# Expert weights loaded later, a rank sum in another PSUM bank, and more filler turns on TensorE

## What was changed

The first expert's pieces are issued one pair later each, its last between two stores of x. Of the second expert, two pieces go between stores of x, and the other six behind the arrival of the last pair's block means; the wait for the last pair's values ahead of two pieces goes. The noise is loaded behind those means and ahead of the six pieces, and no longer in the first pair. GpSimd's splits move one pair back in the same way. The rank sum goes to another PSUM bank, and its wait for ScalarE's third copy out of the old one goes. TensorE makes 22 filler turns in place of 8 ahead of the first tile's x, and 8 new ones behind it.

```diff
-        rank_bank = p01[:, 0:NT * E]
+        rank_bank = p23[:, BANK + P:BANK + P + NT * E]
...
-        PIECES_BESIDE = [((0, 0), (0, 1)), ((0, 2),), ((0, 3),), ((0, 4),), ((0, 5), (0, 6)), ((0, 7),), (), ()]
-        PIECES_BEHIND_V = (3, 4)
-        PIECES_BETWEEN_STORES = (0, 1, 2)
-        PIECES_BEHIND_MEANS = (5, 6, 7)
+        PIECES_BESIDE = [(), ((0, 0), (0, 1)), ((0, 2), (0, 3)), ((0, 4),), ((0, 5),), ((0, 6),), (), ()]
+        PIECES_BETWEEN_STORES = ((0, 7), (1, 4), (1, 0))
+        PIECES_BEHIND_MEANS = (1, 3, 2, 5, 6, 7)
...
-            last_slot = (PAIRS - 1) % VBUF
-            last_v = 16 * ((PAIRS - 1) // VBUF + 1) + (32 if last_slot < 2 else 0)
...
-                if n == 0:
-                    sp.dma_start(noise_sb[:], noise.rearrange("(t p) e -> p t e", p=P)).then_inc(noise_loaded, 16)
-                if n == PAIRS - 3:
-                    sp.wait_ge(v_loaded[(PAIRS - 1) % VBUF], last_v)
-                    for c in PIECES_BEHIND_V:
-                        load_piece(1, c)
                 if n >= 1 and n % 2 == 0:
                     for g in range(GROUPS):
                         store_x(n - 1, g)
                         if n == PAIRS - 2:
-                            load_piece(1, PIECES_BETWEEN_STORES[g])
+                            load_piece(*PIECES_BETWEEN_STORES[g])
             sp.wait_ge(means_loaded[(PAIRS - 1) % VBUF], 16 * MEAN_LOADS * ((PAIRS + 1) // VBUF))
+            sp.dma_start(noise_sb[:], noise.rearrange("(t p) e -> p t e", p=P)).then_inc(noise_loaded, 16)
             for c in PIECES_BEHIND_MEANS:
                 load_piece(1, c)
...
-            pieces_between = [(), (0,), (1,), (2,), (3,), (4, 5), (6,), (7,)]
+            pieces_between = [(), (), (0,), (1,), (2,), (3, 4), (5,), (6, 7)]
...
-            pe.wait_ge(second_lo, 3)
             nc.tensor.matmul(rank_bank, before[:], r_sc[:, 8, :], start=True, stop=False)
...
             second_low_part(5)
-            keep_warm(8, p01[:, BANK:BANK + P])
+            keep_warm(22, p01[:, BANK:BANK + P])
...
                 turn_x(t, half, uses)
+                if age == 0:
+                    keep_warm(8, p01[:, BANK:BANK + P])
```

## What the kernel has to compute

```python
x = attention(q, k, v)            # 2 x 8 heads, 768 positions, head size 64
# each query sees the keys less than 16 positions away, and for each block of 32 keys
# the maximum of its keys (score + log 32) with the mean of its values
x = x.reshape(1536, 512)
# mixture of experts: 8 experts, 512 -> 1024 -> 512, two for each token
noisy = x @ w_gate + log1p(exp(x @ w_noise)) * noise
top2 = the two largest of noisy; weights = softmax over them
x = sum over top2 of weight * (relu(x @ w1[e]) @ w2[e])
# dense layer: 512 -> 2048 -> 512
h = x @ w_in
out = max(0.01 * h, h) @ w_out
```

## Where the time went without the edit

| | |
|---|---|
| time, median of 3 runs | 781.47 us (779.7 to 783.51) |
| the profiled execution's own time | 787.29 us |
| its span | 785.7 us |
| TensorE matmul busy (PE) | 754.9 us, 96% of the span |
| GpSimd busy (POOL) | 368.6 us, 47% |
| VectorE busy (DVE) | 262.0 us, 33% |
| ScalarE busy (ACT) | 230.0 us, 29% |
| DMA | 97.74 MB, mean 124 GB/s |

### One profiled run, no edit

How to read it: one execution, slowest core, us unless ns; L and a number is a source line. 1 busy time by engine, 2 the same in 40 slices (tenths; PEclk the granted TensorE clock), 3 DMA queues, 4 the chain that set the end, 5 groups by cost and what they waited for, 6 DMA issues and landing times.

```text
span 785.7 us, 13043 instructions
## 1 busy us (share of the span) xinstructions
PE 754.9 (96%) x4475; PEld 618.3 (79%) x4476; DVE 262.0 (33%) x457; ACT 230.0 (29%) x384; POOL 368.6 (47%) x313
## 2 busy tenths in 40 slices
PE   7888795999999999999999999999999999999998
PEld 6666554888888888888888888888888888888886
DVE  2788672212212122121221222245433334332223
ACT  2677662222121221212212122144222222222212
POOL 5388725579787788848388861910010001000000
PEclk7999999999999999999999999999999999999999
DMA  9989746983544626243453621352011101010001
GB/s 180 199 188 226 250 158 188 343 285 122 180 153 109 224 84 223 86 155 120 137 183 118 216 80 48 113 203 79 28 54 28 54 0 53 0 54 0 1 1 53
DMA packets 77041, 97.74 MB, mean 124 GB/s; under 512 B 45768, under 2 KB 49008, under 8 KB 76976
## 3 DMA queue, kind: packets, MB, share of 16 engines
q1 hardware_dynamic: 58832, 45.52, 20.8%
q0 software_dynamic: 12464, 43.79, 17.4%
q10 hardware_dynamic: 5712, 7.99, 2.7%
HBM read 75.43 MB, written 23.59 MB: 126 GB/s over the span
## 4 chain that ended last, share of the span: by engine, by line
PE 90%; DMA 3%; DVE 2%; issue 2%; ACT 2%; POOL 0%; ACTq 0%; SPq 0%; POOLq 0%; DVEq 0%
PE p L1435 43%; PE p L1538 6%; PE p L1540 6%; PE p L1539 6%; PE p L1553 5%; PE p L1555 5%; PE p L1554 5%; PE p L1427 4%; DMA v_win<-in_v 2%; PE p L1422 2%; PE p L1389 1%; PE p L1246 1%; ACT scores L674 1%; PE p L1267 1%; DVE scores L884 1%
## 5 line engine op out<-in xcount | busy, mean ns | idle before, releaser
L573 POOL TENSOR_TENSOR w_lo<-stage,w_hi 128x1024 fp32r<-128x1024 f32 x56 | 134.1, 2395 | 4.7
L1435 PE MATMUL p<-w_hi,xT_hi 128*128 x240 | 96.6, 402 | 0.0
L1435 PE MATMUL p<-w_hi,hT_hi 128*128 x240 | 96.6, 402 | 0.0
L1435 PE MATMUL p<-w_hi,xT_lo 128*128 x240 | 94.0, 392 | 0.0
L1435 PE MATMUL p<-w_lo,hT_hi 128*128 x240 | 94.0, 391 | 0.0
L1435 PE MATMUL p<-w_lo,xT_hi 128*128 x240 | 93.9, 391 | 0.0
L1435 PE MATMUL p<-w_hi,hT_lo 128*128 x240 | 93.5, 390 | 0.0
L660 POOL DMA_INDIRECT y_pick<-y_by_tile,slots x20 | 19.1, 958 | 157.7 <-PE p L1525 132.6
L1538 PE MATMUL p<-f_xT_hi,w_hi 128*128 (+2 forms) x200 | 77.2, 386 | 1.0 <-DVE f_xT_lo L1123 0.8
L804 ACT CAST hT_hi<-p 128x1024 fp32r<-128x1024 f32 x30 | 30.4, 1015 | 158.5 <-PE p L1427 150.6
L1540 PE MATMUL p<-f_xT_hi,w_lo 128*128 (+2 forms) x200 | 76.2, 381 | 0.0
(11 more groups left out here) (231 smaller groups left out, 1283.1 us busy)
## 6 DMA issues: line engine op xcount, KB each, us to landing
stage<-in_moe_w POOLq DMA_DIRECT2D x48, 512.0 KB, 4.3
w_land<-in_moe_w SPq DMA_DIRECT2D x16, 512.0 KB, 5.3
y_by_tile<-y_row ACTq DMA_DIRECT2D x29, 256.0 KB
x_by_tile<-x_ring SPq DMA_DIRECT2D x28, 256.0 KB
x_row<-x_by_tile SPq DMA_DIRECT2D x28, 256.0 KB
v_win<-in_v SPq DMA_DIRECT2D x8, 384.0 KB, 5.8
x_tokens<-x_out SPq DMA_DIRECT2D x12, 256.0 KB, 5.4
out<-f_y SPq DMA_DIRECT2D x9, 256.0 KB, 2.0
```

Of the source, the lines that this page charges most:

```text
L573: pool.tensor_tensor(w_lo[:, par, cols], stage[:, c % STAGES, :], w_hi[:, par, cols].bitcast(F32), ALU.subtract).then_inc(lo_split, 1)
L1435: last = nc.tensor.matmul(bank, a, w, start=(c == 0 and i == 0), stop=(c == left_hi.shape[1] - 1 and i == 2))
```

## Measured

Run time stayed within half a per cent, down by 0.46%.

The changed kernel takes 778.72 us, the median of 20 runs (775.16 to 786.87), against 781.83 us for the kernel before (20 runs, 779.7 to 786.04). The ratio is 0.9954, with a 95% interval of 0.994 to 0.9968: 0.46% faster, about 3.6 us. The ratio leaves out the slowest run, 786.87 us, in which the chip was in a slower state; the medians given here are 3.1 us apart.

What follows compares the result with a forecast made beforehand. It took the kernel's end as TensorE-bound, so only what leads to the first expert tile could gain: 2.2 us (loads) + 0.85 (bank) - 0.1 (filler), about 3 us off 781.5, giving 778.5 us, range 774.5 to 782.5.

Steps and rivals of the forecast that it cites:

- The wait for the last pair's values: Late in attention, TensorE stood still 2.1 us for the last pair's values; 1.5 us of that was counted as gain.
- The earlier pairs are held by ScalarE and VectorE, so nothing there.: In the attention pairs before the last, ScalarE and VectorE were taken to set the pace, so no gain was counted.
- The block means of the last pair: Late in attention, TensorE's 0.7 us wait for GpSimd's rows of block means was counted as gained in full.
- The bank of the rank sum, 0.85 us.: In routing, another bank removes the rank sum's wait for a ScalarE copy, saving 0.85 us wholly on the chain.
- The filler, charged at 0.1 us.: Around the first x, 14 more turns fill 1.61 us ahead and 8 fill 0.87 us behind, costing 0.1 us.
- The 5.48 us ahead of the first turn of h stay.: Ahead of the first turn of h, 5.48 us were said to be untouched by the change and to stay.
- The route to a slower kernel: Behind the means, crawling pieces and last stores delay the gate copy or first gather: about 786 us; slower by over 0.5%: 0.09.

## Review

### Why the prediction was right, and where its sum was only right by luck

The main cause of the 0.46% is the new load order: alone it made the kernel faster by 0.32% (ratio 0.9968, 0.9952 to 0.9985), about 2.5 us. The rank sum's other bank adds 0.96 us in the profiles. The prediction, 778.5 us, took 2.2 us for the loads and 0.85 us for the bank, less 0.1 us for filler, off 781.5 us; measured are 778.72 us. The two parts measure close to their terms, but inside the first a loss that was put at nothing was made up for by gains that nobody had counted. That is luck.

- **The wait for the last pair's values, predicted to shrink by 1.5 us.** This step held, and was somewhat small. TensorE waited 2.09 to 2.61 us for them in the three profiles with all pieces where they were, and 0.31 to 0.61 us in the three with the new order: 1.9 us less. In the queue ahead of these values one 512 KB piece stands where there were two, and from issue to landing they took 6.8 to 7.1 us instead of 9.0 to 9.3. The Trainium skill, in "DMA: Bandwidth & Descriptors", section "Queues, rings and completion order", says that each DMA engine takes the descriptors of one queue in order. By that rule a piece ahead of the values on SyncE's queue holds them up; the traces agree, with the landing times above. Behind the values the queue has one piece in either order.
- **"The earlier pairs are held by ScalarE and VectorE, so nothing there."** This step failed. The kernel's description says that the first expert's pieces go one pair later each, but three of the eight stay where they were, and so the third pair has two pieces where it had one. The values issued behind them then took 7.4 to 8.0 us to land, with the old order 5.8 to 6.7 us. TensorE waited 0.86, 1.38 and 1.69 us for them, two pairs ahead of the last; with the old order it waited 0.73 us there in one profile of three and not at all in the others. The two pairs from 47 to 68 us took 21.2 us on the mean instead of 20.0: 1.1 us lost. With only the first expert's pieces later the wait is there too (1.07 us), with only the second expert's it is not. The trace of the kernel before gave the warning, as its DMA engines were 88% busy from 40 to 72 us.
- **The block means of the last pair, predicted at 0.7 us.** With a full clock in both it is 0.4 us: from the last pair's first matmul on its values to the routing part it took 23.40 us before, and 23.01 and 23.02 us with the new order. The prediction gives 1.5 MB fewer around the last block means; the queue has two pieces fewer there, 1 MB, and the third is the one ahead of the values.
- **What made up for the miss was left out of the sum.** From 68 us to the routing part the new order took 33.4 us on the mean instead of 36.8: 3.4 us less, where 2.2 were counted. With the 1.1 us lost ahead of it 2.3 us are left, close to the 2.5 us of the timed runs. Of the 3.4 us, 1.9 are the wait for the last values. Another 1.1 come behind it, and most of them are TensorE's clock: in two of the three profiles with the old order, after waits of 2.40 and 2.61 us, the granted clock fell to half, 1.2 GHz, for 3.4 and 7 us, and the stretch behind the wait took 23.83 and 25.25 us, against 23.40 us in the one where it did not fall. After the waits of 0.31 to 0.61 us it never fell there. The last 0.3 us lie ahead of the wait (9.96 us instead of 10.15 to 10.33), and nothing explains them. The Trainium skill says in "TensorE: Matmul & The Clock Gate", section "HAM oscillation — how this bites in real kernels", that a long enough wait for a DMA between bursts of matmuls makes the next burst start at the low clock; the traces agree after 2.40, 2.61 and 2.73 us, while the wait of 2.09 us did not do it.
- **How much of the gain is the clock stays open.** The above is three profiles against three. Over the timed runs the mean granted clock was 0.9955 with the whole change (19 runs) and 0.9923 before (29 runs). Among runs of the same kernel the time went up by about 3.7 us for each 0.01 of clock lost, a fit over six kernels. By this estimate 1.2 us of the whole gain come with the clock. But with the load order alone the clock was 0.9932, which by the same estimate is 0.3 us of its 2.5.
- **The two experts' pieces do little when moved one without the other.** With only the first expert's pieces later the ratio was 0.9999 (0.9981 to 1.0016), with only the second expert's 0.9993 (0.9977 to 1.0009). The first kernel still waited 1.56 us for the last values, for a reason that the queue does not show, paid 1.07 us two pairs earlier, and waited 1.61 us at the last block means, ahead of which three pieces now went out together where there were two; behind that wait the clock was at half for 3.4 us, and from the last values to the routing part it took 25.81 us instead of 23.40. The second left 2.73 us for the last values. That the two fall short of the whole order is suggested and not shown: the intervals of the three overlap, and neither moves the noise.
- **The bank of the rank sum, 0.85 us.** Right in the profiles. From the first routing product to the first x it took 18.49 us on the mean with the new bank and 19.45 us with the old one. The matmul no longer waits for ScalarE's copy, and VectorE behind it no longer waits for the matmul. With the bank alone the timed ratio, 0.9983 (0.9967 to 1.0), does not tell this from nothing.
- **The filler, charged at 0.1 us.** Its direction was not seen: with the filler alone the ratio was 0.9994 (0.9974 to 1.0013), and the change without it took 0.9934 of the time before, with it 0.9954, with intervals that overlap. In the profiles it costs nothing: between the turn of x and the first product there are 1.51 us with eight turns in between and 1.50 us without. It may guard against something: in three of the six profiles without it the clock fell in that gap, and the first tile's product came 1.6 us later (6.84 to 6.87 us instead of 5.26); in the two with it, it did not. Two profiles are too few to show it. It would be worth 0.8 us on the mean if half of all runs did so, which is less than these runs can measure.
- **"The 5.48 us ahead of the first turn of h stay."** They did not: they are a late copy on ScalarE in the one profiled execution of the kernel before, and in the seven other profiles 0.67 or 0.68 us stand there. The sum was taken off the timed runs and had no term for them, so this cost it nothing.
- **The route to a slower kernel did not open.** The six pieces behind the last means were issued by 94.8 us and the last stores by 100.7 us. ScalarE waited for none of these pieces, and the gather of the first x started at 118.37 us, when the DMA engines had been idle since 112 us.

### To carry to other kernels

In a stretch where the DMA engines are nearly full, a large transfer moved away from one small, urgent load lands ahead of another: list every load that something waits for, and count what stands ahead of each of them in the queue, also where no wait shows yet. Here one piece of 512 KB less or more ahead of the values made them land about 2 us sooner or about 1.5 us later, on the mean of the profiles. A wait on TensorE can have a second price in the clock behind it, so removing its last two microseconds can bring more than two. Where a profiled pair differs by more than the timed runs do (here 7.1 against 3.6 us), look for an event that stands in one profile alone before explaining it by the change.

### What was not expected of the hardware

- The granted clock fell to half after TensorE had stood still for 2.40, 2.61 and 2.73 us ahead of the last pair's block means, and stayed there for 3.4, 7 and 4 us; after 2.09 us in the kernel before it stayed full. The length of one wait does not decide it: the clock also fell after a wait of 1.61 us at the last block means, with only the first expert's pieces later, and did not after 1.69 us at 60 us in the changed kernel. The same gap around the first x (1.6 us, a burst of 0.6 us, 0.9 us) brought it down in three profiles of six and left it alone in the others.
- Once, ScalarE began a copy 4.8 us after all that the profile shows it waiting for, at the first such copy of a new part of the program, while the DMA engines were about 90% busy. It was seen in one profile of eight, and why it happens stays open.
